# A fused depthwise mix and two feed-forward layers on one core: pairs of chunks in groups of 3, 3 and 2, with the in_b_lo products as 64-row tiles

**Profiler page.** One profiled execution on the slowest core, in us unless ns is written; L12 is line 12 of the kernel. 1 busy time (PEld: TensorE's weight loads), 2 busy tenths in 40 slices (PEclk: granted clock), 3 DMA queues, 4 the chain that ended last, 5 costly groups with the idle time before them and its releaser, 6 DMA issues.

```text
span 2358.0 us, 27200 instructions
## 1 busy us (share of the span) xinstructions
PE 2326.6 (99%) x10240; PEld 1924.9 (82%) x10240; DVE 1562.5 (66%) x1787; ACT 1467.5 (62%) x1620; POOL 1332.0 (56%) x588
## 2 busy tenths in 40 slices
PE   5999999999999999999999999999999999999998
PEld 4888888888888888888888888888888888888887
DVE  7777777777777777877655555555555555555554
ACT  5777777777777777777755545555555455555553
POOL 2555555555555555655565555555555555555554
PEclk9999999999999999999999999999999999999999
DMA  4101011011010111210111111111011111110100
GB/s 90 32 18 33 17 33 33 17 33 32 18 33 17 33 33 26 51 41 29 54 36 41 27 34 41 25 36 40 22 41 27 34 41 25 36 41 21 40 14 14
DMA packets 245557, 77.23 MB, mean 33 GB/s; under 512 B 219824, under 2 KB 223920, under 8 KB 245424
## 3 DMA queue, kind: packets, MB, share of 16 engines
q1 hardware_dynamic: 243760, 75.27, 13.5%
q10 hardware_dynamic: 1664, 0.21, 0.1%
HBM read 46.07 MB, written 29.36 MB: 32 GB/s over the span
## 4 chain that ended last, share of the span: by engine, by line
PE 98%; DVE 1%; DMA 0%; issue 0%; ACT 0%; SPq 0%; ACTq 0%
PE acc_a L244 30%; PE acc_b L250 20%; PE slot L214 10%; PE slot L215 10%; PE slot L217 10%; PE slot L219 10%; PE slot L220 10%; DVE mixed L409 0%; DMA all_taps<-in_weight 0%; DMA stage<-in_moe_w_out 0%; DVE in_a_lo L440 0%; DVE phase L446 0%; DVE mixed L406 0%; DVE in_b_lo L440 0%; DVE g L459 0%
## 5 line engine op out<-in xcount | busy, mean ns | idle before, releaser
L591 POOL TENSOR_TENSOR g_lo<-g,g_hi 128x1024 fp32r<-128x1024 f32 x512 | 1249.9, 2441 | 1003.2 <-DVE g_hi L471 477.2
L353 ACT ACTIVATE phase<-slot 128x1024 f32<-128x1024 f32 x256 | 263.4, 1029 | 548.1 <-PE slot L220 548.1
L465 DVE SCALAR_TENSOR_TENSOR g<-phase,slot 128x1024 f32<-128x1024 f32 x256 | 312.6, 1221 | 318.3 <-ACT phase L355 316.4
L446 DVE SCALAR_TENSOR_TENSOR phase<-phase,slot 128x1024 f32<-128x1024 int32 x256 | 312.6, 1221 | 255.5 <-ACT phase L337 255.4
L343 ACT ACTIVATE phase<-phase 128x1024 f32<-128x1024 f32 x256 | 272.1, 1063 | 249.0 <-DVE phase L446 248.2
L214 PE MATMUL slot<-xa_hi,in_a_hi 128*128 128x512 f32 x1024 | 400.2, 391 | 25.0 <-DVE in_a_lo L440 18.2
L215 PE MATMUL slot<-xa_hi,in_a_lo 128*128 128x512 f32 x1024 | 399.8, 390 | 0.0
L219 PE MATMUL slot<-xb,in_b_hi 128*128 128x512 f32 x1024 | 399.2, 390 | 0.0
L217 PE MATMUL slot<-xa_lo,in_a_hi 128*128 128x512 f32 x1024 | 399.1, 390 | 0.0
L220 PE MATMUL slot<-xb,in_b_lo 128*128 128x512 f32 x1024 | 399.1, 390 | 0.0
L244 PE MATMUL acc_a<-g_hi,out_a_hi 128*128 128x512 f32 x1024 | 315.2, 389 | 0.0
(11 more groups left out here) (74 smaller groups left out, 2287.3 us busy)
## 6 DMA issues: line engine op xcount, KB each, us to landing
x_raw<-mid SPq DMA_DIRECT2D x64, 256.0 KB, 2.9
mid<-y_a SPq DMA_DIRECT2D x32, 256.0 KB, 2.0
mid<-y_b SPq DMA_DIRECT2D x32, 256.0 KB, 2.4
x_t<-mid SPq DMA_DIRECT2D x64, 128.0 KB, 3.4
out<-out_t SPq DMA_DIRECT2D x128, 64.0 KB, 1.9
x_raw<-in_x SPq DMA_DIRECT2D x112, 68.0 KB, 2.4
x_raw<-in_x SPq DMA_DIRECT2D x118, 36.0 KB, 2.1
out<-out_t SPq DMA_DIRECT2D x128, 32.0 KB, 1.6
```

The lines of the kernel that those rows point to most:

```text
L446: dve.scalar_tensor_tensor(phase[:, s, :], phase[:, s, :].bitcast(I32), QUARTER, slots[s][:], ALU.subtract, ALU.subtract).then_inc(reduced, 1)
L465: dve.scalar_tensor_tensor(g[:, n % 2, :], phase[:, s, :], 1.0, slots[s][:], ALU.subtract, ALU.max).then_inc(g_ready, 1)
L591: pool.tensor_tensor(g_lo[:, n % G_BUFS, :], g[:, n % 2, :], g_hi[:, n % G_BUFS, :].bitcast(F32), ALU.subtract).then_inc(g_lo_ready, 1)
```

**Timings so far.**

| what | value |
|---|---|
| median time | 2360.73 us |
| the profiled execution's own time | 2359.75 us |
| its span | 2358.0 us |
| PE busy | 2326.6 us, 99%, 10240 matmuls |
| PE weight loads busy | 1924.9 us, 82% |
| DVE busy | 1562.5 us, 66% |
| ACT busy | 1467.5 us, 62% |
| POOL (GpSimd) busy | 1332.0 us, 56% |
| chain that ended last | PE 98%, DVE 1% |
| mean granted TensorE clock | 0.998 |

**Computes.**

```python
# x: (4, 4096, 192), weight: (8, 7); 16384 tokens in all
w = softmax(weight, axis=-1)                       # 7 taps for each head
out[b, s, h*24 + g] = sum_k w[h, k] * x_pad[b, s + k, h*24 + g]   # causal, 6 zeros in front
x = out.reshape(16384, 192)
h = x @ moe_w_in            # (192, 2048)
x = (h * cos(h)) @ moe_w_out    # (2048, 192)
h = x @ moe2_w_in
return where(h > 0, h, exp(min(h, 0)) - 1) @ moe2_w_out
```

**Patch.**

- The product with in_b_lo takes only the 64 high rows. The second half's product uses partitions 64 to 127, where a new tile, xb_hi2, holds a copy of the high part; so the two halves of a pair are two 64-row matmuls on different rows of the array, which write two banks.
- The 8 pairs of a tile go through TensorE in groups of 3, 3 and 2: the first products of one group, with its 64-row matmuls in one run, then the second products of the group before.
- The phase buffers and g become one ring of five buffers (work), and g_hi and g_lo have three buffers instead of four.
- mixed has two buffers. The mix steps of VectorE stand between the groups, and GpSimd waits for them at three pairs of a tile of layer 1.
- ScalarE and VectorE take the pairs group by group.

```diff
-G_BUFS = 4
+G_BUFS = 3
+RING = 5
+GROUPS = ((0, 1, 2), (3, 4, 5), (6, 7))
...
+        xb_hi2 = sb("xb_hi2", [P, 2, TOK], F32R)
+        work = sb("work", [P, RING, 1024])
...
-                    mm = pe.matmul(dst, lhsT=layer.in_b_lo[:, f], rhs=xb[:, b, :], start=False, stop=True)
...
+        def half_rows(pe, n, start=False, stop=False):
+            layer, r, b = layers[n // PAIRS1], n % PAIRS, n // PAIRS % 2
+            for half, src in enumerate((xb, xb_hi2)):
+                rows = slice(half * DB, (half + 1) * DB)
+                f = slice((2 * r + half) * P, (2 * r + half + 1) * P)
+                dst = slots[n % SLOTS][:, half * TOK:(half + 1) * TOK]
+                mm = pe.matmul(dst, lhsT=layer.in_b_lo[rows, f], rhs=src[rows, b, :], start=start, stop=stop)
+            return mm
+
+        def wait_slot(pe, n):
+            if n >= SLOTS:
+                pe.wait_ge(g_ready, n - SLOTS + 1)
...
+        def first_products(pe, tile, pairs):
+            n = tile * PAIRS + pairs[0]
+            others = [tile * PAIRS + r for r in pairs[1:]]
+            wait_slot(pe, n)
...
+            full_rows(pe, n, ("hi", "lo", "b"), start=True)
+            wait_slot(pe, others[-1])
+            half_rows(pe, n, stop=True).then_inc(h_ready, 1)
+            for m in others:
+                half_rows(pe, m, start=True)
+            for m in others:
+                full_rows(pe, m, ("hi", "lo", "b"), stop=True).then_inc(h_ready, 1)
...
+            for tile in range(2 * TILES):
...
+                if tile > 0:
+                    first_products(pe, tile, GROUPS[0])
+                    for r in GROUPS[2]:
+                        second_product(pe, (tile - 1) * PAIRS + r)
...
+                first_products(pe, tile, GROUPS[1])
+                for r in GROUPS[0]:
+                    second_product(pe, tile * PAIRS + r)
+                first_products(pe, tile, GROUPS[2])
...
+                for r in GROUPS[1]:
+                    second_product(pe, tile * PAIRS + r)
...
-            act.activation(xb[:, b, :], x_raw[:, b, TOK:2 * TOK], ACT.Copy).then_inc(x_hi[1], 1)
+            act.activation(xb[0:DB, b, :], x_raw[0:DB, b, TOK:2 * TOK], ACT.Copy)
+            act.activation(xb_hi2[DB:P, b, :], x_raw[DB:P, b, TOK:2 * TOK], ACT.Copy).then_inc(x_hi[1], 1)
...
+        BEHIND_MIXES = (GROUPS[0][0], GROUPS[1][1], GROUPS[2][0])
...
+            for tile in range(2 * TILES):
+                for r in range(PAIRS):
+                    if tile < TILES and r in BEHIND_MIXES:
+                        pool.wait_ge(mix_step, mixes_by(tile, BEHIND_MIXES.index(r)))
...
+                    g_lo_part(pool, tile * PAIRS + r)
```

More of the change, by code:

```diff
@@ L21 @@
 QUARTER = 0.25
-LEAD = 4
-G_BUFS = 4
+G_BUFS = 3
+RING = 5
 SLOTS = 3
+GROUPS = ((0, 1, 2), (3, 4, 5), (6, 7))
 class Weights:
@@ L79, in mixed_ffn_kernel @@
         x_swap = x_t[:].rearrange("p (a n) -> p a n", a=2)
-        mixed = sb("mixed", [P, 2, TOK])
+        mixed = sb("mixed", [P, 2, TOK + HALF])
         xa_hi = sb("xa_hi", [P, 2, TOK], F32R)
@@ L164, in mixed_ffn_kernel @@
         PIECE_TILE = TILES - 1 - PIECES
+        LO_BEFORE_ROUND = (2, 3, 1, 4, 5)
         def stage_view(m):
@@ L204, in wait_out_stored, with full_rows @@
             eng.wait_ge(out_stored[t % BATCH], 16 * STORES * (t // BATCH + 1))
-        def first_part(pe, n, terms):
+        def full_rows(pe, n, terms, start=False, stop=False):
             layer, r, b = layers[n // PAIRS1], n % PAIRS, n // PAIRS % 2
@@ L213, in first_part @@
                 if "hi" in terms:
-                    mm = pe.matmul(dst, lhsT=layer.in_a_hi[:, f], rhs=xa_hi[:, b, :], start=True, stop=False)
+                    mm = pe.matmul(dst, lhsT=layer.in_a_hi[:, f], rhs=xa_hi[:, b, :], start=start, stop=False)
                     mm = pe.matmul(dst, lhsT=layer.in_a_lo[:, f], rhs=xa_hi[:, b, :], start=False, stop=False)
@@ L218, in first_part @@
                 if "b" in terms:
-                    mm = pe.matmul(dst, lhsT=layer.in_b_hi[:, f], rhs=xb[:, b, :], start=False, stop=False)
-                    mm = pe.matmul(dst, lhsT=layer.in_b_lo[:, f], rhs=xb[:, b, :], start=False, stop=True)
-            return mm
-        def first_product(pe, n):
+                    mm = pe.matmul(dst, lhsT=layer.in_b_hi[:, f], rhs=xb[:, b, :], start=False, stop=stop)
+            return mm
+        def half_rows(pe, n, start=False, stop=False):
[7 more added lines that the diff above has]
+        def wait_slot(pe, n):
             if n >= SLOTS:
                 pe.wait_ge(g_ready, n - SLOTS + 1)
-            if n % PAIRS == 0:
-                l, t = n // PAIRS1, n % PAIRS1 // PAIRS
+        def first_products(pe, tile, pairs):
+            n = tile * PAIRS + pairs[0]
+            others = [tile * PAIRS + r for r in pairs[1:]]
+            wait_slot(pe, n)
+            if pairs[0] == 0:
+                l, t = tile // TILES, tile % TILES
                 pe.wait_ge(x_hi[l], 2 * (t + 1))
@@ L272, in tensor_program @@
             pe.wait_ge(w_lo, 1)
-            first_part(pe, 0, ("hi",))
-            first_part(pe, 1, ("hi",))
+            full_rows(pe, 0, ("hi",), start=True)
+            full_rows(pe, 1, ("hi",), start=True)
             pe.wait_ge(xa_lo_ready[0], 1)
-            first_part(pe, 0, ("lo",))
+            full_rows(pe, 0, ("lo",))
             pe.wait_ge(x_hi[0], 2)
@@ L279, in tensor_program @@
             pe.wait_ge(w_lo, FIRST_PIECES)
[L280 to L285, removed]
-                    pe.wait_ge(w_lo, PIECES - 1)
-                if n == PAIRS // 2:
-                    pe.wait_ge(w_lo, PIECES)
[L289 to L293, removed]
+            full_rows(pe, 0, ("b",))
+            half_rows(pe, 0, stop=True).then_inc(h_ready, 1)
+            half_rows(pe, 1)
+            half_rows(pe, 2, start=True)
+            full_rows(pe, 1, ("lo", "b"), stop=True).then_inc(h_ready, 1)
+            full_rows(pe, 2, ("hi", "lo", "b"), stop=True).then_inc(h_ready, 1)
+            for tile in range(2 * TILES):
+                if tile == TILES:
+                    pe.wait_ge(w_lo, 2 * PIECES)
+                if tile > 0:
+                    first_products(pe, tile, GROUPS[0])
+                    for r in GROUPS[2]:
+                        second_product(pe, (tile - 1) * PAIRS + r)
+                else:
+                    pe.wait_ge(w_lo, PIECES - 1)
+                first_products(pe, tile, GROUPS[1])
+                for r in GROUPS[0]:
+                    second_product(pe, tile * PAIRS + r)
+                first_products(pe, tile, GROUPS[2])
+                if tile == 0:
+                    pe.wait_ge(w_lo, PIECES)
+                for r in GROUPS[1]:
+                    second_product(pe, tile * PAIRS + r)
+            for r in GROUPS[2]:
+                second_product(pe, (2 * TILES - 1) * PAIRS + r)
         def hi_parts1(act, t):
@@ L301, in hi_parts1 @@
                 act.wait_ge(h_ready, PAIRS * (t - 1))
-            act.activation(xa_hi[:, b, :], mixed[:, 0, :], ACT.Copy).then_inc(x_hi[0], 1)
+            act.activation(xa_hi[:, b, :], mixed[:, b, 0:TOK], ACT.Copy).then_inc(x_hi[0], 1)
             act.wait_ge(mix_step, MIX * (t + 1))
-            act.activation(xb[0:DB, b, 0:HALF], mixed[0:DB, 1, 0:HALF], ACT.Copy)
-            act.activation(xb[DB:P, b, HALF:TOK], mixed[DB:P, 1, 0:HALF], ACT.Copy)
-            act.activation(xb[0:DB, b, HALF:TOK], mixed[DB:P, 1, 0:HALF], ACT.Copy).then_inc(x_hi[0], 1)
+            src = mixed[:, b, TOK:TOK + HALF]
+            act.activation(xb[0:DB, b, 0:HALF], src[0:DB], ACT.Copy)
+            act.activation(xb_hi2[DB:P, b, HALF:TOK], src[DB:P], ACT.Copy)
+            act.activation(xb[0:DB, b, HALF:TOK], src[DB:P], ACT.Copy)
+            act.activation(xb_hi2[DB:P, b, 0:HALF], src[0:DB], ACT.Copy).then_inc(x_hi[0], 1)
         def hi_parts2(act, t):
@@ L333, in round_turns @@
         def round_turns(act, n):
-            if n == 1:
-                act.wait_ge(w_lo, 3)
+            if n < RING:
+                act.wait_ge(w_lo, LO_BEFORE_ROUND[n])
+            else:
+                act.wait_ge(g_lo_ready, n - RING + 1)
             act.wait_ge(h_ready, n + 1)
-            act.activation(phase[:, n % SLOTS, :].bitcast(I32), slots[n % SLOTS][:],
+            act.activation(work[:, n % RING, :].bitcast(I32), slots[n % SLOTS][:],
                            ACT.Identity, bias=QUARTER).then_inc(rounded, 1)
@@ L341, in cosine @@
             act.wait_ge(reduced, n + 1)
-            s = n % SLOTS
-            act.activation(phase[:, s, :], phase[:, s, :], ACT.Sin, scale=-TWO_PI).then_inc(func1, 1)
+            buf = work[:, n % RING, :]
+            act.activation(buf, buf, ACT.Sin, scale=-TWO_PI).then_inc(func1, 1)
         def g_hi_on_act(act, n):
@@ L347, in g_hi_on_act @@
             wait_freed(act, n)
-            act.activation(g_hi[:, n % G_BUFS, :], g[:, n % 2, :], ACT.Copy).then_inc(g_hi1, 1)
```

(222 more changed lines are left out.)

17 lines of the change are left out of this document (5 added, 12 removed).

**Estimate beforehand.** The prediction took TensorE to bound the kernel, busy for 99% of the span. Its sum was 2360.7 - 116 + 63 + 5 = about 2312 us, named as 2305 us, with a range of 2255 to 2372 us.

**Outcome.** Faster: a run takes 0.69% less time than it did.

The changed kernel takes 2344.20 us (median of 4 runs, 2344.08 to 2344.78) against 2360.64 us before (median of 4 runs), a ratio of 0.9931 with a 95% interval of 0.9914 to 0.9948. It is faster by 16.4 us; the forecast was 55.7 us.

What follows compares the result with a forecast made beforehand.

Steps and rivals of the forecast that it cites:

- the price of a passage between whole-array and 64-row matmuls: On TensorE, 384 passages, twice in each of 192 groups, each exposing 0.163 us as the pipeline empties: 63 us added.
- the allowance for new waits, start and end: Only 5 us added for new waits on other engines and for the kernel's start and end.
- TensorE bounds the kernel: TensorE is busy for 99% of the span, its matmuls issued back to back, each costing 0.227 us of the path.
- The two 64-row matmuls run side by side: In first products on TensorE, a pair of in_b_lo matmuls needs the time of one: 512 x 0.227 = 116 us saved.
- The way to the other side: Each TensorE passage also exposes a 0.188 us weight load: 72 us more, about 2384 us; slower by over 0.2%: chance 0.18.
- The other engines keep up: A slot's 4.5 us chain in layer 1 leaves some 1.8 us to spare; GpSimd and VectorE keep slack.
- The named time: 2305 us for the whole kernel, against a sum of about 2312 us, weighing cheaper passages a little more than dearer ones.

**Why the direction of the prediction was right and its size wrong.**

The change made the kernel faster by 16.4 us (2360.64 to 2344.20 us), where 55.7 us were forecast (2305 us). The terms that failed are the price of a passage between whole-array and 64-row matmuls (63 us forecast, 84 us measured) and the allowance for new waits, start and end (5 us forecast, about 16 us measured). The main cause of the outcome: running the two in_b_lo matmuls of a pair side by side takes 116 us off a path that TensorE bounds, but its passages into and out of the 64-row form take back 84 us, and two stalls that the new order of the other engines brings take back 19 us; start and end are 3 us shorter. With whole-array in_b_lo products in the same new order the kernel took 2375.74 us: the 64-row form is worth 31.5 us, and the rest of the change without it is 15.2 us slower than the kernel before.

- **TensorE bounds the kernel: right.** It is busy for 98 to 99% of the span, and the tile period, 36.27 us before and 35.77 us after, moves with what TensorE alone has to do.
- **The two 64-row matmuls run side by side, 512 x 0.227 = 116 us: right.** They start within 0.01 us of each other. With both on the same 64 rows the kernel took 2461.25 us, 117.1 us more.
- **Each of 384 passages empties the pipeline and costs 0.163 us, the part of a matmul that its successor covers, 63 us in all: too small.** One way in and out measures 0.437 us, 0.219 us a passage, so 192 x 0.437 = 84 us. At each passage two distances of starts are 0.32 to 0.34 us instead of 0.227 us, where I counted one longer by 0.163 us. With about 510 ways in and out instead of 192 the kernel took 2476.45 us, 132.3 us more, close to 318 x 0.43 us and above the 104 us of my price. The Trainium skill, in TensorEngine Tiling (Array Packing), section Key Properties, says that changing the tiling mode drains TensorE; the trace agrees that a change of form costs time, and puts it at 0.20 us going in and 0.24 us coming out. That the pipeline runs empty in it is not shown by any run.
- **The way to the other side, a whole weight load of 0.188 us exposed at each passage on top (0.351 us, 2384 us): not at that size.** The passage costs 0.219 us with all that belongs to it, 0.056 us over the forecast price and less than a third of a load. The load does start late, together with its matmul by the records, so part of the price may be the load; this stays open.
- **The other engines keep up, 5 us for new waits, start and end: the steady state right, the two ends of layer 1 wrong.** TensorE waits for another engine in no tile in the middle of either layer. But I checked the pipeline only for a tile in the middle. In the first tile GpSimd waited for the third tile's mixes (VectorE's steps that make a tile's input) before it made xa_lo of the second tile: TensorE idled for 10.1 us, then ran for a while at half clock, and that tile took 12.7 us too long. With that one instruction moved ahead the kernel took 2332.55 us, 11.7 us less. At the end of layer 1 there are no mixes left to wait for, so GpSimd's wait, which had also kept its g_lo out of VectorE's way, was passed at once. Two VectorE instructions on xb that take 0.42 us elsewhere then took 2.66 and 2.47 us beside two g_lo, and one of the next tile took 2.92 instead of 0.69 us; TensorE idled for 3.2 and 1.0 us, ran at half clock for some us after the first of these waits, and the two tiles there took 6.3 us too long. With two waits added for GpSimd at that place the kernel took 2337.79 us, 6.4 us less. The Trainium skill, in SBUF — State Buffer, section SBUF: two separate sides, describes a port pair of VectorE and GpSimd that whoever starts first holds for its whole instruction, also against a VectorE operation with two SBUF inputs; the trace agrees, as the 0.42 us instruction ended only after the 2.4 us one of GpSimd, which had started 0.03 us before it.
- **The named time was set 7 us below the sum of 2312 us, as cheaper passages seemed likelier than dearer ones: wrong.** They were dearer.

Of the 39 us between 2305 and 2344.20 us, the passages make up 21 us, the stalls with start and end about 11 us, and the named time's distance from its sum 7 us. The sum by the terms as measured is -31.5 us for 63 tile periods (each 8 x 0.2267 - 3 x 0.437 = 0.50 us shorter), +19.3 us for the stalls and -3.2 us at start and end, -15.4 us in all, which is the difference of the two spans.

**What to carry to other kernels.**

Count the changes of form before the matmuls saved: here a way in and out of the 64-row form cost 0.43 to 0.44 us and a side-by-side pair of 512 columns saved 0.227 us. By these figures one pair for each way in and out loses, as was measured, two come out about even (0.45 against 0.44 us) and three save some 0.24 us; these last two are estimates. When the order of the engines is rewritten, walk through the first tile, the last one and the boundary between stages on their own: a wait that stands for something else ("behind the mixes") holds too long where the pipeline fills, and protects nothing where its work has run out. A single wait of 10.1 us on the engine that bounds the kernel, with the half clock behind it, cost here as much as 0.50 us a tile gained in 24 tiles.

**What the runs showed of the hardware.**

- Two 64-row matmuls on different rows of the array start within 0.01 us of each other and share one step of about 0.23 us. On the same rows they take one step each (a kernel with both on rows 0 to 63 was 117.1 us slower over 512 pairs).
- Each change between the whole-array and the 64-row form, in either direction, stretched two steps of 0.227 us to 0.32 to 0.34 us, and in the group shown the weight loads (PEld) stood still for 0.35 and 0.37 us before the first load of the new form. Which part of this is the pipeline running empty and which is the late load stays open; no run tells them apart.
- A VectorE operation on 64 x 256 elements with both inputs in SBUF took 2.66 instead of 0.42 us when a g_lo of GpSimd (128 x 1024 elements, 2.4 us) had started 0.03 us before it; one on 64 x 512 took 2.92 instead of 0.69 us.
- After TensorE had stood still for 10.1 us, its steps were 0.43 us instead of 0.227 us at first; over the 6 us from 69 us on the granted clock was 0.56 of the full one. At the end of layer 1 the clock was still full while TensorE stood still for 3.2 us, and 0.66 over the 5 us from 1148 us on, after it had resumed at 1148.24 us.
